# Two-layer MoE kernel on one core: banks and buffers at the seam between the layers, and the order of the last pair's products, sums and stores

**Profile.** One profiled execution on the slowest core, in us unless ns is written; L12 is line 12 of the kernel. 1 busy time (PEld: TensorE's weight loads), 2 busy tenths in 40 slices (PEclk: granted clock), 3 DMA queues, 4 the chain that ended last, 5 costly groups with the idle time before them and its releaser, 6 DMA issues.

```text
span 1026.7 us, 13488 instructions
## 1 busy us (share of the span) xinstructions
PE 1005.0 (98%) x4734; PEld 895.8 (87%) x4734; DVE 785.0 (76%) x1110; ACT 576.9 (56%) x915; POOL 10.2 (1%) x11
## 2 busy tenths in 40 slices
PE   9999999999999999999998999999999999999993
PEld 8888888888888888889997888888888888889993
DVE  7789878878777777777776576886886886886875
ACT  6676555555445444444445556666666656656662
POOL 0300000000000000000000000000000000000000
PEclk9999999999999999999999999999999999999997
DMA  9902323323112020142004234345345345333342
GB/s 348 365 15 72 108 84 90 119 63 108 78 21 62 6 57 41 18 148 116 1 36 179 72 106 156 109 115 189 108 104 198 107 93 198 107 82 138 108 113 36
DMA packets 120498, 109.72 MB, mean 107 GB/s; under 512 B 96256, under 2 KB 102656, under 8 KB 117888
## 3 DMA queue, kind: packets, MB, share of 16 engines
q1 hardware_dynamic: 120304, 108.81, 32.8%
q10 hardware_dynamic: 144, 0.26, 0.1%
HBM read 83.23 MB, written 25.82 MB: 106 GB/s over the span
## 4 chain that ended last, share of the span: by engine, by line
PE 97%; DVE 1%; ACT 1%; issue 0%; POOL 0%; DVEq 0%; ACTq 0%; POOLq 0%
PE bank L1061 72%; PE bank L1205 21%; PE bank L1071 4%; PE bank L1089 0%; ACT g_pair_parts L729 0%; ACT g_pair L720 0%; DVE out_tile L1005 0%; ACT g_pair_parts L736 0%; DVE y1T_parts L876 0%; DVE g_forms L942 0%; DVE m_tile L987 0%; DVE m_tile L990 0%; PE bank L1104 0%; PE bank L1110 0%; DVE m_tile L997 0%
## 5 line engine op out<-in xcount | busy, mean ns | idle before, releaser
L1061 PE MATMUL bank<-x_parts,w_in_parts 128*128 128x512 f32 (+1 forms) x1152 | 276.2, 377 | 3.8 <-ACT g_pair L720 3.8
L1061 PE MATMUL bank<-g_parts,w_out_parts 128*128 128x512 f32 (+1 forms) x1152 | 274.9, 375 | 0.0
L1061 PE MATMUL bank<-xT_parts,a_w_in 128*128 128x512 f32 (+1 forms) x1152 | 274.4, 375 | 0.0
L1061 PEld LDWEIGHTS bank<-x_parts,w_in_parts 128*128 128x128 f32 x1152 | 218.2, 190 | 31.5 <-ACT g_pair L720 4.2
L700 ACT ACTIVATE g_raw<-bank 128x512 f32<-128x512 f32 (+1 forms) x192 | 112.8, 588 | 234.4 <-PE bank L1061 222.7
L1205 PE MATMUL bank<-g_pair_parts,w_forms 128*128 128x512 f32 (+1 forms) x1008 | 244.2, 376 | 0.0
L1061 PEld LDWEIGHTS bank<-xT_parts,a_w_in 128*128 128x128 f32 x1152 | 217.7, 189 | 26.0
L1061 PEld LDWEIGHTS bank<-g_parts,w_out_parts 128*128 128x128 f32 x1152 | 217.7, 189 | 25.8
L1205 PEld LDWEIGHTS bank<-g_pair_parts,w_forms 128*128 128x128 f32 x1008 | 191.3, 190 | 22.5
L720 ACT ACTIVATE g_pair<-bank 128x512 f32<-128x512 f32 (+1 forms) x192 | 112.9, 588 | 138.4 <-PE bank L1061 134.7
L911 DVE TENSOR_SCALAR g_raw<-g_raw 128x512 f32<-128x512 f32 (+1 forms) x192 | 80.1, 417 | 92.8 <-ACT g_raw L700 92.0
(11 more groups left out here) (78 smaller groups left out, 348.5 us busy)
## 6 DMA issues: line engine op xcount, KB each, us to landing
w_forms<-w_forms SPq DMA_DIRECT2D x48, 896.0 KB, 4.6
y_parts<-y1T_parts SPq DMA_DIRECT2D x10, 1024.0 KB, 3.9
x_parts<-y_parts SPq DMA_DIRECT2D x10, 1024.0 KB, 8.2
w_forms<-w_out_forms SPq DMA_DIRECT2D x8, 896.0 KB, 4.7
early_qk<-q SPq DMA_DIRECT2D x23, 256.0 KB, 7.7
early_qk<-k SPq DMA_DIRECT2D x22, 256.0 KB, 8.1
out<-out_tile SPq DMA_DIRECT2D x40, 128.0 KB, 2.7
v_in<-v SPq DMA_DIRECT2D x36, 128.0 KB, 3.4
```

The lines of the kernel that those rows point to most:

```text
L1061: mm = pe.matmul(dst, lhsT, rhs, start=first and n == 0, stop=last and n == len(todo) - 1)
```

**Old kernel.**

| what | value |
|---|---|
| median of 3 runs | 1027.95 us (1026.35 to 1029.41) |
| the profiled execution: its time, its span | 1028.46 us, 1026.7 us |
| TensorE matmuls busy | 1005.0 us, 98% of the span |
| VectorE busy, ScalarE busy | 785.0 us (76%), 576.9 us (56%) |
| share of TensorE in the chain that ended last | 97% |
| SiLU of one product (L720, ScalarE) | 588 ns |
| hi parts of two pair sums (L729), of plain operands (L736, mean of two sizes), ScalarE | 1035 ns, 821 ns |
| first two pair sums (L942), lo parts of two sums (L955), lo parts of three plain operands (L961), VectorE | 1202 ns, 1200 ns, 1718 ns |
| output store of 128 KB (median of 40), issue to landing | 2.7 us |
| last 16 stores, issue to landing | 2.1 us |
| granted TensorE clock, 542 to 560 us and 560 to 570 us | 0.99 and 0.68 |

**Computes.**

```python
def _attn_ref(q, k, v, tau):          # q, k, v: 1 x 6016 x 256
    qn = q / (np.linalg.norm(q, axis=1, keepdims=True) + 1e-06)
    kn = k / (np.linalg.norm(k, axis=1, keepdims=True) + 1e-06)
    s = kn.transpose(0, 2, 1) @ qn / tau
    s = s - s.max(-1, keepdims=True)
    a = np.exp(s)
    a /= a.sum(-1, keepdims=True) + 1e-09
    return v @ a
def _moe_ref(x, w_in, w_out):         # layer 1: 256 -> 2048 -> 256
    h = x @ w_in
    g = np.where(h > 0.0, h, np.exp(np.minimum(h, 0.0)) - 1.0)
    return g @ w_out
def _moe2_ref(x, w_in, w_out):        # layer 2: 256 -> 2048 -> 256
    h = x @ w_in
    g = h * (1.0 / (1.0 + np.exp(-h)))
    return g @ w_out
x = _attn_ref(q, k, v, tau).reshape(6016, 256)
out = _moe2_ref(_moe_ref(x, ...), ...)
```

**Patch.** At the seam between the layers: the eight products up of the first two pairs use the banks 0, 1, 2, 3, 0, 4, 5, 0, and each waits only for the SiLU that last read its bank; the last two evictions of y1 (ScalarE's and VectorE's) move from behind pair 0 to behind pair 1; y1T_parts gets an address that the second g_pair_parts buffer doesn't share, and ScalarE's wait for the spill is dropped; the first five matmuls down of pair 0 run ahead of the first product up of pair 2; only M2 and M3 (banks 6 and 7) wait for y1's eviction. Some buffers of the early attention stage exchange addresses for this.

At the end: the plain operands of the last pair are split ahead of the sums, its products run in the order M1, M2, M3, M6, M5, M7, M4, ScalarE copies M1 alone, VectorE adds the others one by one straight from PSUM (seven additions of one block each, each block transposed as soon as it is there), and the output goes in 8 stores instead of 16, the last two of them issued by ScalarE's queue. A declaration of the semaphore l_done is left out below.

```diff
+LAST_PRODUCTS = (M1, M2, M3, M6, M5, M7, M4)
+FIRST_H = (0, 1, 2, 3, 0, 4, 5, 0)
 M_ACT, M_DVE = (M7, M5, M2), (M6, M4, M1, M3)
...
         gp = place("g_parts", [P, N_H, 2, T], F32R)
-        at_y1 = cursor[0]
-        y1T = place("y1T_parts", [P, 2, CB, T], F32R)
         at_stage = cursor[0]
...
         forms = place("w_out2_forms", [P, 2, N_PRODUCTS, 2, P], F32R)
+        at_y1 = cursor[0]
+        y1T = place("y1T_parts", [P, 2, CB, T], F32R)
         form_raw = place("w_out2_form_sums", [P, 2, N_PRODUCTS, 2, P], F32, at_forms)
...
                place("g_pair_parts1", [P, 2, N_PRODUCTS, T], F32R, at_g)]
-        assert at_wout1 + 2 * N_PRODUCTS * T * 4 <= at_x and at_g + 2 * N_PRODUCTS * T * 4 <= at_stage
+        assert at_wout1 + 2 * N_PRODUCTS * T * 4 <= at_x and at_g + 2 * N_PRODUCTS * T * 4 <= at_y1
         cursor[0] = at_x
...
         assert cursor[0] <= at_g
-        cursor[0] = at_stage
+        cursor[0] = at_g + 2 * N_PRODUCTS * T * 4
         mc = place("m_tile", [P, N_PRODUCTS + 2, T], F32)
...
         assert cursor[0] <= at_x
-        cursor[0] = at_xb
+        cursor[0] = at_g
         qk += [place(f"early_qk{b}", [P, 2, CHUNK, C], F32) for b in range(8, NQ)]
-        assert cursor[0] <= at_win1
-        sq_sum = place("early_square_sums", [P, 2, CHUNK, C], F32, at_g)
-        cursor[0] = at_g + 2 * T * 4
-        sq = place("early_squares", [P, NSQ, 2, CHUNK, C], F32)
-        assert cursor[0] <= at_y1
-        cursor[0] = at_forms
+        sq_sum = place("early_square_sums", [P, 2, CHUNK, C], F32)
         rq = place("early_q_norm", [P, C], F32)
...
         aT = place("early_aT_parts", [P, 2, CB, C], F32R)
+        assert cursor[0] <= at_y1
+        cursor[0] = at_xb
+        sq = place("early_squares", [P, NSQ, 2, CHUNK, C], F32)
         wo1raw = place("early_w_out1", [P, FB, C], F32)
+        assert cursor[0] <= at_xb + 4 * 2 * CB * T * 4
...
-        LAST_ORDER = ((0, 1), (1, 1), (1, 0), (0, 0))
...
-            return bank[(4 * k + i) % N_H if u is TWO[0] and k < LAG_PAIRS else 0]
+            return bank[FIRST_H[4 * k + i] if u is TWO[0] and k < LAG_PAIRS else 0]
+        H_FREE = [max([0] + [m + 1 for m in range(n) if FIRST_H[m] == b]) for n, b in enumerate(FIRST_H)]
...
+        def last_store(eng, a, i):
+            eng.dma_start(rows_of_tile(out, NT - 2 + a, T_LAST)[i],
+                          tile_blocks(o_sb[:, a], T_LAST)[i * BLK:(i + 1) * BLK]).then_inc(d_out, 16)
...
-            def last_store(a, c):
-                sp.wait_ge(y2_out, 4 * (NU - 1) + LAST_ORDER.index((c, a)) + 1)
-                rows = rows_of_tile(out, NT - 2 + a, T_LAST)
-                for i in range(A):
-                    sp.dma_start(rows[i].rearrange("p (g c) i -> p g c i", c=CB)[:, :, c, :],
-                                 o_sb[i * BLK:(i + 1) * BLK, a, 0:T_LAST // BLK, c, :]).then_inc(d_out, 16)
...
             tile_moves(NU - 1, 1, last=True)
-            for c, a in LAST_ORDER:
-                last_store(a, c)
-            sp.wait_ge(d_out, 16 * A * 2 * (NU - 1) + 16 * A * 4)
+            sp.wait_ge(y2_out, 4 * (NU - 1) + 3)
+            for i in range(A):
+                last_store(sp, 0, i)
+            sp.wait_ge(y2_out, 4 * (NU - 1) + 4)
+            for i in range(A // 2):
+                last_store(sp, 1, i)
+            sp.wait_ge(d_out, 16 * A * 2 * NU)
...
                     act.wait_ge(p_down, pair(u, k) - 1)
-                if u.fixed == 0 and k == 1:
-                    act.wait_ge(d_spill, 16 * NT)
                 act.wait_ge(t_sum, 3 * pair(u, k) + (1, 3)[s])
...
                         silu(u, k, i)
-                    if u is TWO[0] and k == 0:
+                    if u is TWO[0] and k == 1:
                         y1_hi_of(ONE[-1])
             tiles_two(act, tile)
+            act.wait_ge(p_down, pair(LAST, PAIRS - 1) - 1)
+            for s in range(2):
+                plain_hi(LAST, PAIRS - 1, s)
             for s in range(2):
                 sums_hi(LAST, PAIRS - 1, s)
-            for s in range(2):
-                plain_hi(LAST, PAIRS - 1, s)
-            for m in M_ACT:
-                m_copy(LAST, m)
+            act.wait_ge(y2_out, 4 * LAST.number)
+            act.wait_ge(l_done, 1)
+            act.activation(mc[:, M1, 0:LAST.n].rearrange("p (w x) -> p w x", w=4),
+                           m_banks[M1][:, 0:LAST.n].rearrange("p (x w) -> p w x", w=4), ACT.Copy).then_inc(m_act, 1)
+            act.wait_ge(y2_out, 4 * LAST.number + 4)
+            for i in range(A // 2, A):
+                last_store(act, 1, i)
...
                         sums_lo(*back, 1)
-                    if u is TWO[0] and k == 0:
-                        y1_lo_of(ONE[-1])
                     if u.before:
...
                         plain_lo(*back)
+                    if u is TWO[0] and k == 1:
+                        y1_lo_of(ONE[-1])
...
             pair_sums(LAST, PAIRS - 1, 2)
+            plain_lo(LAST, PAIRS - 1)
             sums_lo(LAST, PAIRS - 1, 0)
             sums_lo(LAST, PAIRS - 1, 1)
-            plain_lo(LAST, PAIRS - 1)
-            for m in M_DVE[:3]:
-                m_copy(LAST, m)
-            for step in (0, 1, 3):
-                c_sums(LAST, step)
-            n = 4 * (NU - 1)
-            dve.wait_ge(c_out, n + 2)
-            dve.tensor_tensor(mc[:, C21, 0:LAST.n], mc[:, M4, 0:LAST.n], mc[:, U3, 0:LAST.n], ALU.add).then_inc(c_out, 1)
-            for c, a in LAST_ORDER[:3]:
-                c_transpose(LAST, c, a)
-            dve.wait_ge(p_down, PAIRS * NU)
-            by_w = lambda x: x.rearrange("p (w x) -> p w x", w=4)
-            dve.tensor_tensor(by_w(mc[:, C12, 0:LAST.n]), m_banks[M3][:, 0:LAST.n].rearrange("p (x w) -> p w x", w=4),
-                              by_w(mc[:, U4, 0:LAST.n]), ALU.add).then_inc(c_out, 1)
-            c_transpose(LAST, *LAST_ORDER[3], done=5)
+            n = 4 * LAST.number
+            def last_sum(dst, in_bank, in_slot, after=0):
+                dve.wait_ge(l_done, LAST_PRODUCTS.index(in_bank) + 1)
+                dve.wait_ge(m_act, 3 * LAST.number + 1)
+                if after:
+                    dve.wait_ge(c_out, n + after)
+                dve.tensor_tensor(mc[:, dst, 0:LAST.n].rearrange("p (w x) -> p w x", w=4),
+                                  m_banks[in_bank][:, 0:LAST.n].rearrange("p (x w) -> p w x", w=4),
+                                  mc[:, in_slot, 0:LAST.n].rearrange("p (w x) -> p w x", w=4), ALU.add).then_inc(c_out, 1)
+            U2 = M6
+            last_sum(C11, M2, M1)
+            c_transpose(LAST, 0, 1, done=1)
+            last_sum(U2, M6, M1)
+            last_sum(U4, M5, U2, after=2)
+            last_sum(C12, M3, U4, after=3)
+            c_transpose(LAST, 0, 0, done=4)
+            last_sum(U3, M7, U2, after=2)
+            last_sum(C22, M5, U3, after=5)
+            c_transpose(LAST, 1, 0, done=6)
+            last_sum(C21, M4, U3, after=5)
+            c_transpose(LAST, 1, 1, done=7)
...
                     pe.wait_ge(d_x[u.b][a], 16 * u.half + 16)
-                ring_of_h = u is TWO[0] and k < LAG_PAIRS
-                pe.wait_ge(u_act, up_of(u, k, i) - (N_H - 1 if ring_of_h else 0))
+                if u is TWO[0] and k < LAG_PAIRS:
+                    pe.wait_ge(u_act, up_of(u, 0, 0) + H_FREE[4 * k + i])
+                else:
+                    pe.wait_ge(u_act, up_of(u, k, i))
                 product(h_bank(u, k, i)[:, 0:u.n],
...
                         pe.wait_ge(t_lo, 2 * pair(u, k) + 2)
-                        if k == 0 and u is TWO[0]:
-                            pe.wait_ge(y1_lo, CB * NT)
+                    if k == 0 and u is TWO[0] and m in (M2, M3) and part == 0:
+                        pe.wait_ge(y1_lo, CB * NT)
                     if part == 0 and k == 0 and u is not TWO[0]:
...
                     for i in range(4):
+                        first = u is TWO[0] and k == LAG_PAIRS and i == 0
+                        if first:
+                            pair_down(*back, *PARTS_OF_SLOT[i:i + 2])
                         pair_up(u, k, i)
-                        if back:
+                        if back and not first:
                             pair_down(*back, *PARTS_OF_SLOT[i:i + 2])
...
             tiles_two(pe, tile)
-            for k in range(PAIRS - LAG_PAIRS, PAIRS):
-                pair_down(LAST, k, 0, N_PRODUCTS * len(PARTS))
+            pair_down(LAST, PAIRS - 2, 0, N_PRODUCTS * len(PARTS))
+            k = PAIRS - 1
+            pe.wait_ge(d_ring[k % N_RING], 16 * (2 * LAST.number + k // N_RING) + 16)
+            pe.wait_ge(r_lo, pair(LAST, k) + 1)
+            for m in LAST_PRODUCTS:
+                form, operand = PRODUCTS[m]
+                if m == M6:
+                    pe.wait_ge(t_lo, 2 * pair(LAST, k) + 2)
+                for part, (x, y) in enumerate(PARTS):
+                    mm = pe.matmul(m_banks[m][:, 0:LAST.n], ring[k % N_RING][:, form, x, :],
```

(3 more changed lines are left out.)

**After the run.** Run time went down by 0.98%.

The changed kernel takes 1017.64 us (median of 4 runs, 1017.20 to 1018.55) against 1027.86 us before (median of 4 as well, 1026.35 to 1029.41): 10.2 us less, ratio 0.9902 with a 95% interval of 0.9884 to 0.9919. The kernel before spreads more than the changed one: in all of its executions in this study it lies between 1025.65 and 1029.41 us, with mean granted clocks from 0.994 down to 0.990, and the changed kernel has 0.996 to 0.997. The span of the profiled execution went from 1026.7 to 1015.5 us, 11.2 us.

A forecast was written before the change was run, and what follows sets the result against it. TensorE was taken to bound the kernel almost everywhere except the seam between the layers and the end; gains of 4.7 and 6.9 us sum to 11.6, taking 1027.95 to 1016.4, predicted as 1016.5 us, between 1014.2 and 1020.3.

The forecast's parts named there:

- the seam between the layers: Between layer 1 and layer 2: of 6.9 us lost there by TensorE, the change gives back 4.7 us.
- the end: After TensorE's last matmul: additions run during the last products, six sync-queue stores follow, landing by 1019.8; gain 6.9 us.
- the gap and its after-effect: Behind 30 matmuls between the layers: TensorE idles 3.79 us, then loses 3.1 us more at a lower clock.
- The two remaining waits: Ahead of pair 2's second and third products: 1.0 and 1.2 us, since y1's eviction now sits behind pair 1.
- The way to a slower kernel: Two pauses and the new order hold TensorE's clock lower some 30 us, losing 15 us: 1031.4 us; chance of slower 0.01.

**Why the prediction was right in its sum, and which terms were mis-sized.**

The prediction was 1016.5 us with a range of 1014.2 to 1020.3, made of 4.7 us at the seam between the layers and 6.9 us at the end. The time was 1017.64 us, 10.2 us less than before, by 4.8 us at the seam (28.1 to 23.3 us from layer 2's first product up to pair 2's fourth) and 5.5 us at the end (16.8 to 11.3 us from TensorE's end to the end of the span). Two places where TensorE stood aside were shortened; the long middle, where TensorE alone sets the pace, stayed as it was: from that fourth product to TensorE's end it is 439.1 us in both kernels.

**The seam: the gap and its after-effect were one cost, and that was read rightly.** The step was that TensorE loses 3.79 us idle and 3.1 us more in slow matmuls, and that a pause broken into shorter ones would not bring the clock down. The idle time went from 3.79 to 1.77 us and the slow matmuls went away. Before, the granted clock was 0.68 on the mean of 560 to 570 us, between the half level (1.2 GHz) and the full one (2.4 GHz); in the changed kernel it was 1.00. The gap was the cause of the slow stretch: in the kernel before, with 15 matmuls whose result nobody reads laid into the gap and the waits left alone, the six matmuls behind it took 1.56 us instead of 2.93 at a clock of 1.00. The Trainium skill (TensorE: Matmul & The Clock Gate, What's actually happening) describes a gate on TensorE's clock with just these two levels, set by how busy the engine has been; the filled gap agrees. How the gap came about was read too simply, as ScalarE's way from its half of the eviction to a SiLU: the chain also ran through VectorE's half of the eviction (1.16 us) and its first pair sums (1.14 us), and ScalarE sat idle for 1.92 us until they were done.

**What each part of the seam gave.** With the new banks and the early matmuls down, but y1's last eviction left behind pair 0, the stretch from layer 2's first product up to pair 2's fourth took 26.1 us, against 28.1 before and 23.3 with all of the change. TensorE idled 3.98 us in it, no less than before, but in four pieces of at most 1.78 us, and the clock stayed at 1.00. So the banks and the early matmuls gave 2.0 us by keeping the clock up, as much as the filled gap gave, and moving the eviction gave 2.8 us on top of them by taking it out of ScalarE's and VectorE's way while TensorE waited for them. What the eviction's move would give with the old banks, and how the 2.0 us divide between the banks and the early matmuls, stays open. The prediction named both effects and didn't say which part brings which.

**The two remaining waits: right in sum, wrong in place and cause.** Predicted were 1.0 us ahead of pair 2's second product up and 1.2 us ahead of its third, both put down to the eviction. Measured were 1.77 us ahead of the second and about 0.2 us ahead of the third (1.47 us for its six matmuls, where 1.29 is usual). The SiLU that the longer one waited for sat idle itself until VectorE had made the lo parts of pair 0's plain operands (557.37 to 559.12), because it overwrites the buffer that these are made from. The eviction had no part in it: with the eviction put back alone, the same wait took 1.78 us. I had followed ScalarE's queue and left out that the buffer is used again. That the sum came out is luck, two errors that cancelled: 2.2 us predicted, 2.0 measured. The same dependence showed in the kernel before with its gap filled, where the seam came out 2.0 us shorter and not by the 3.1 of the slow stretch: once the matmuls ran at full clock, TensorE met a wait of 0.70 us that the slow ones had covered. (By the medians the filling gave 1.8 us, 1027.78 to 1025.97; the kernel before spreads over 3 us, so the traced seam is the firmer number.)

**The end: 6.9 us predicted, 5.5 measured; this is the term that was too large.** The 1.4 us have two sources. The additions from PSUM were put at 0.58 us, but they took 0.62 us and, each reading the result of the one before, followed at 0.70 us (three in 2.10), so the first store came 3.5 us behind TensorE's end and not 3.0. And from the first store to the end I had 6.9 us, six issues at 0.63 us and a landing, where 7.8 were measured: 0.9 us more. The six issues took 4.93 us and not 3.8, where 0.63 us is what a store of 56 KB took before and these have 112 KB: with all eight on one queue none takes over 0.68 us, and here they take up to 1.10. With 8 stores of 112 KB the DMA engines were busy for mostly nine tenths of their time from about 1008.9 to 1014.2, and landing went up from 2.4 to 3.8 us: that is the limit. Before, with 16 stores of 56 KB, they were at about five tenths and each landed in 2.1 us, and issuing, at 0.63 us each, was the limit. With all eight stores on the sync queue issuing took 5.60 us instead of 4.93, and the end, counted from the last transpose, moved by less than 0.1 us (one run). Each store then landed in 2.4 to 2.5 us, so the DMA engines kept up with the issues: the two limits, about 0.70 us to issue a store and 0.67 us to move it, lie side by side.

**Which half of the end's change did it.** Both, each nearly alone. With sixteen small stores put back into the changed kernel it took 1017.62 us, the same; with the eight stores alone in the kernel before, it took 1023.58 us, 4.1 us faster. The early additions, on the new order of the last products, let the sixteen issues begin 1.3 us ahead of the end of TensorE's last matmul instead of 4.3 us behind it, and the larger stores make the issuing short. From TensorE's end to the end of the span it was 16.8 us before, 12.4 with the stores alone, 11.3 with the rest alone and 11.3 with both: either leaves the other little or nothing to give.

**The way to a slower kernel** that the prediction named, a clock held down for some 30 us by the two short waits, didn't occur: from 560 us on to 1000 us the clock was 1.00.

**What to carry to other kernels.**

A gap of the engine that sets the pace costs its length and what the clock loses behind it: read both in the rows behind the gap, and see whether breaking the gap up is enough where it can't be closed. A cost taken away gives back only what no later wait takes; look for the waits that the slow stretch covered, and follow every reuse of a buffer, not only the queue of each engine. At the end of a kernel, find whether issuing or the DMA engines are the limit before changing the number of stores: here starting earlier and issuing less were two cures for the same limit, and their gains didn't add.

**What the runs showed of the hardware that I had not expected.**

- Four idle pieces of 1.13, 0.82, 0.25 and 1.78 us within 9 us left TensorE's clock at 1.00; one piece of 3.79 us was followed by six matmuls in 2.93 us, where six take 1.29 at full clock.
- The sync queue's six issues took 4.93 us beside ScalarE's two (0.57 to 1.10 us each; ScalarE's 0.69 and 0.72), and eight on the sync queue alone took 5.60 us (0.57 to 0.68 us each). The longest, 1.10 us, began at 1011.54, when ScalarE's two were out (by 1010.42) and the DMA engines were full, so whether the second queue or the full engines slow the issues isn't shown.
- Stores in runs of 128 bytes filled the DMA engines to about nine tenths at some 170 GB/s (0.92 MB in 5.3 to 5.4 us).
